# An attention and two-network kernel: the first queries come by rows, values are projected after the first scores, and the filling's third buffer serves up to pair 8

### Which function is being tuned?

```python
# q: (2, 12288, 128) f32, kv: (2, 384, 32, 128) f32, w_sr: (128, 128) f32
kv_pool = kv.reshape(B, H // r, r, W // r, r, C).mean(axis=(2, 4))   # r = 4
k = v = kv_pool.reshape(B, -1, C) @ w_sr                             # 768 keys
s = (q @ k.transpose(0, 2, 1)) / np.sqrt(C)
a = np.exp(s - s.max(-1, keepdims=True))
a /= a.sum(-1, keepdims=True) + 1e-09
x = (a @ v).reshape(B * S, D)              # 24576 tokens of 128
h = x @ w_in                               # 128 -> 2048
x = (h * np.cos(h)) @ w_out                # first network
h = x @ w2_in
out = (h * (1 / (1 + np.exp(-1.702 * h)))) @ w2_out   # second network
```

### Which lines change?

It has four parts. The first 512 queries come in one load by rows and TensorE transposes them into PSUM, in the place of four loads by 32-column blocks and VectorE's transpose. The values of batch 0 are projected after the first two score blocks, no longer beside each key tile, and their rounding and splitting move accordingly. In the filling the third `h1` buffer serves up to pair 8; `up2(0)` then waits for pair 8 and `up1(11)` for pair 9. ScalarE's roundings stand first in its slots, as VectorE's first split of x2 does; the first turns and the table load move ahead of the last attention step's copies, and the first `reduce_angle` ahead of VectorE's last attention split. In the last slots `store_y` stands between the halves of `lower_g2`.

```diff
--- before.py
+++ after.py
@@ -61,6 +61,7 @@
     DOWN2 = 14
+    THREE = UP2 - 1
     SLOTS2 = STEPS + DOWN2
@@ -93,6 +94,7 @@
 
+    q_first = q[0, 0:TOK, :].rearrange("(s p) c -> p s c", p=P)
     LOADS = P // BLK * 16
@@ -213,7 +215,8 @@
     k_ps = [banks(HT + t, TKEYS) for t in range(HT)]
-    v_ps = [banks(2 * HT + t % 2, TKEYS).rearrange("p (t c) -> p t c", c=C) for t in range(HT)]
+    v_ps = [banks(n, TKEYS).rearrange("p (t c) -> p t c", c=C) for n in (2 * HT, 2 * HT + 1, HT + 1)]
+    q_first_ps = banks(2 * HT + 1, TOK)
 
@@ -253,6 +256,7 @@
 
+    q_first_loaded = sem("q_first_loaded")
     q_loaded = [sem(f"q_loaded{n}") for n in range(2)]
@@ -305,7 +309,7 @@
 
-        return s % 3 if isinstance(s, int) and s < UP2 else p % 2
+        return s % 3 if isinstance(s, int) and s < THREE else (p + 1) % 2
 
@@ -345,11 +349,12 @@
 
+            load_rows(0)
+            sp.dma_start(q_blocks[0][:, :].rearrange("p (s c) -> p s c", c=C),
+                         q_first).then_inc(q_first_loaded, 16)
+            load_rows(1)
             sp.dma_start(w_sr_sb[:, :], w_sr).then_inc(w_sr_loaded, 16)
-            for k in range(3):
-                load_rows(k)
-            move_queries(0, 0)
-            for k in range(3, len(ROW_PIECES)):
+            for k in range(2, len(ROW_PIECES)):
                 load_rows(k)
@@ -606,14 +611,25 @@
 
+            def transpose_first():
+                pe.wait_ge(ident_made, 2)
+                pe.wait_ge(q_first_loaded, 16)
+                for j in range(SUB):
+                    w = slice(j * P, (j + 1) * P)
+                    last = nc.tensor.transpose(q_first_ps[:, w], q_blocks[0][:, w], ident[:, :])
+                last.then_inc(q_transposed, 1)
...
                                  start=True, stop=True).then_inc(k0_made, 1)
-                if t >= 2:
-                    pe.wait_ge(v0_split, t - 1)
+            def project_values(t):
+                at = t * TKEYS
                 for m in range(TKEYS // P):
@@ -624,7 +640,7 @@
                     pe.wait_ge(x1_split, c + 1)
-                if not (isinstance(s, int) and s < UP2):
+                if not (isinstance(s, int) and s < THREE):
                     pe.wait_ge(g1_ready, s * 2 - 2)
@@ -636,8 +652,13 @@
 
+            transpose_first()
             pe.wait_ge(row_mean_made, 3)
             for k, (t, w, n) in enumerate(ROW_PIECES):
+                if w == 0 and t > 0:
+                    if t == 1:
+                        pe.wait_ge(w_sr_loaded, 16)
+                    project_keys(t - 1)
                 pe.wait_ge(rows_summed, k + 1)
@@ -645,17 +666,13 @@
                     last.then_inc(rows_pooled, 1)
-                if w == 0 and t > 0:
-                    if t == 1:
-                        pe.wait_ge(w_sr_loaded, 16)
-                    project_keys(t - 1)
             project_keys(HT - 1)
-            pe.wait_ge(ident_made, 2)
             pe.wait_ge(q_lo_ready, 1)
...
             score(0, 1, 1, 0)
-            pe.wait_ge(v0_split, HT)
+            for t in range(HT):
+                project_values(t)
 
@@ -677,6 +694,8 @@
                         up1(i, i, 0)
+                    if b == 0 and static and s == 0:
+                        pe.wait_ge(v0_split, HT)
                     pe.wait_ge(probs_ready, s + (b * SB + 1))
@@ -734,7 +753,7 @@
                 elif isinstance(j, int) and j == 0:
-                    pe.wait_ge(g1_ready, 2 * UP2)
+                    pe.wait_ge(g1_ready, 2 * (THREE - 2))
                 else:
@@ -773,9 +792,9 @@
         def _(act):
-            def split_queries(c, n):
+            def split_queries(c, n, src=None):
                 act.wait_ge(q_transposed, c + 1)
-                nc.scalar.activation(q_hi[n][:, :], q_t[n][:, :], ACT.Copy,
+                nc.scalar.activation(q_hi[n][:, :], q_t[n][:, :] if src is None else src, ACT.Copy,
                                      scale=SCALE).then_inc(q_hi_ready, 1)
@@ -807,21 +826,30 @@
+            def round_values(t):
                 act.wait_ge(v0_made, t + 1)
...
 
+            split_queries(0, 0, q_first_ps)
             copy_tile(0)
-            split_queries(0, 0)
             round_keys(0)
...
             exponentials(0, 0, 0)
+            round_values(0)
             exponentials(1, 1, 1)
-            split_queries(1, 1)
+            round_values(1)
+            round_values(2)
+            def count_turns(i, p):
+                act.wait_ge(h1_ready, i + 1)
+                nc.scalar.activation(turns[p % 4][:, :], h1[buffer1(i, p)], ACT.Copy, bias=0.25,
+                                     scale=1.0 / (2 * math.pi)).then_inc(turns_ready, 1)
@@ -833,6 +861,9 @@
                                  else r + before // 2)
+                    if final and static and s == SB - 1:
+                        count_turns(0, 0)
+                        nc.scalar.activation(silu_probe[:, :], half_pi[:, :], ACT.Silu)
                     for h in range(2):
@@ -843,15 +874,12 @@
                         exponentials(s + (b * SB + 2), (j + 2) % SUB, (p + 2) % 4)
+                    if b == 0 and static and s == 0:
+                        split_queries(1, 1)
                     if j == 3 and not (final and static and c + 2 >= CB):
...
-            def count_turns(i, p):
-                act.wait_ge(h1_ready, i + 1)
-                nc.scalar.activation(turns[p % 4][:, :], h1[buffer1(i, p)], ACT.Copy, bias=0.25,
-                                     scale=1.0 / (2 * math.pi)).then_inc(turns_ready, 1)
 
@@ -876,29 +904,24 @@
 
-            count_turns(0, 0)
-            nc.scalar.activation(silu_probe[:, :], half_pi[:, :], ACT.Silu)
             for r, p in steps(act, SLOTS2, BODY, HEAD2, TAIL2):
...
                 c, evict = (p - DOWN1 - PAIRS) // PAIRS, p % PAIRS == DOWN1
-                first = static and r * BODY + p == DOWN1 + PAIRS
-                if evict and within(r, p, DOWN1 + PAIRS) and not first:
+                if evict and within(r, p, DOWN1 + PAIRS):
                     round_x2(r * 2 + c, c % 2)
...
                     gelu(r * BODY + (p - UP2 - 1), (p - UP2 - 1) % BODY)
-                filling = static and r * BODY + p < UP2
+                if static and r * BODY + p - 2 in BY_SCALAR:
+                    round_g1(r * BODY + p - 2)
+                filling = static and r * BODY + p < THREE
                 if filling and r * BODY + p > 0:
...
                     count_turns(r * BODY + p, p)
-                if first:
-                    round_x2(0, 0)
-                if static and r * BODY + p - 2 in BY_SCALAR:
-                    round_g1(r * BODY + p - 2)
 
@@ -929,15 +952,19 @@
+            def split_values(t):
...
 
-            def split_queries(c, n):
+            def split_queries(c, n, src=None):
                 dve.wait_ge(q_hi_ready, c + 1)
-                nc.vector.scalar_tensor_tensor(q_lo[n][:, :], q_t[n][:, :], SCALE,
+                nc.vector.scalar_tensor_tensor(q_lo[n][:, :], q_t[n][:, :] if src is None else src,
+                                               SCALE,
                                                q_hi[n][:, :].bitcast(F32), ALU.mult,
@@ -978,13 +1005,13 @@
 
-            for k in range(4):
+            for k in range(2):
                 sum_rows(k)
-            transpose_queries(0, 1)
+            split_queries(0, 0, q_first_ps)
+            for k in range(2, 4):
+                sum_rows(k)
             split_keys(0)
-            sum_rows(4)
-            split_queries(0, 0)
-            for k in range(5, len(ROW_PIECES)):
+            for k in range(4, len(ROW_PIECES)):
                 sum_rows(k)
@@ -1000,8 +1027,11 @@
             maximum(1, 1, 1)
-            transpose_queries(1, 1)
             invert_total(0, 0)
+            split_values(0)
+            invert_total(1, 1)
+            split_values(1)
+            split_values(2)
 
@@ -1011,13 +1041,18 @@
                         lower_probabilities(s + (b * SB - 1), (j - 1) % SUB)
-                    if not (final and static and s + 1 >= SB):
+                    if not (final and static and s + 1 >= SB) and not (b == 0 and static and s == 0):
                         invert_total(s + (b * SB + 1), (j + 1) % SUB)
...
                         maximum(s + (b * SB + 2), (j + 2) % SUB, p % 2)
+                    if b == 0 and static and s == 0:
+                        transpose_queries(1, 1)
+                    if b == 0 and static and s == 1:
+                        split_queries(1, 1)
                     if j == 2 and not (final and static and c + 2 >= CB):
-                        transpose_queries(p // SUB, r + (b * CB // 2 + 2))
-                    if j == 0 and not (final and static and c + 1 >= CB):
+                        transpose_queries(p // SUB, r + (b * CB // 2 + 1 + p // SUB))
+                    if j == 0 and not (final and static and c + 1 >= CB) and not (
+                            b == 0 and static and s == 0):
```

(31 more changed lines are left out.)

### What does the profiler show before the change?

The page is one execution under the profiler, slowest core; times in us unless marked ns, Lnnn a source line. Parts: engine busy times, 40 slices in busy tenths (PEclk is TensorE's granted clock), DMA queues, the critical chain, the costliest instruction groups (busy, mean ns, idle before and its releaser), DMA issues.

```text
span 2695.2 us, 42537 instructions
## 1 busy us (share of the span) xinstructions
PE 2660.4 (99%) x13342; PEld 2255.1 (84%) x13342; DVE 2097.1 (78%) x2773; ACT 1917.9 (71%) x2497; POOL 2028.6 (75%) x1904
## 2 busy tenths in 40 slices
PE   7999999999999999999999999999999999999999
PEld 6999999977888888888888888888888888888887
DVE  6888888876777777777777777777777777777775
ACT  4777777766776777777777777777777777777776
POOL 2887677558877778787878777787878787778773
PEclk9999999999999999999999999999999999999999
DMA  7323222200000000000000000000000000000000
GB/s 193 71 48 80 74 47 47 58 20 5 16 8 16 8 16 15 9 16 8 16 8 16 8 16 8 16 14 10 16 8 16 8 16 8 16 8 16 13 8 12
DMA packets 220708, 67.65 MB, mean 25 GB/s; under 512 B 204544, under 2 KB 204672, under 8 KB 219776
## 3 DMA queue, kind: packets, MB, share of 16 engines
q1 hardware_dynamic: 219616, 67.07, 11.0%
q10 hardware_dynamic: 1056, 0.13, 0.0%
HBM read 42.01 MB, written 25.17 MB: 25 GB/s over the span
## 4 chain that ended last, share of the span: by engine, by line
PE 97%; DVE 1%; ACT 1%; POOL 1%; issue 0%; SPq 0%; DMA 0%; ACTq 0%; POOLq 0%
PE psum L561 31%; PE psum L562 30%; PE psum L563 30%; PE psum L687 5%; POOL g_lo L546 0%; DMA kv_all<-in_kv 0%; SPq L345 0%; ACT turns L853 0%; DVE neg_max L954 0%; PE psum L644 0%; DVE g L1042 0%; ACT g L858 0%; POOL probs L483 0%; ACT g_hi L872 0%; ACT g_hi L865 0%
## 5 line engine op out<-in xcount | busy, mean ns | idle before, releaser
L546 POOL TENSOR_TENSOR g_lo<-g,g_hi 128x512 fp32r<-128x512 f32 x768 | 1123.7, 1464 | 75.3 <-ACT g_hi L872 14.9
L1049 DVE TENSOR_TENSOR g_lo<-g,g_hi 128x1024 fp32r<-128x1024 f32 (+1 forms) x396 | 598.4, 1511 | 433.0 <-ACT g L867 428.6
L543 POOL CAST g_hi<-g 128x512 fp32r<-128x512 f32 x754 | 531.8, 705 | 360.8 <-DVE g L1042 360.8
L865 ACT ACTIVATE g_hi<-psum 128x1024 fp32r<-128x1024 f32 (+1 forms) x396 | 397.8, 1005 | 435.7 <-PE psum L563 435.7
L561 PE MATMUL psum<-g_hi,w_lo 128*128 128x512 f32 x1536 | 600.3, 391 | 11.9 <-POOL g_lo L546 6.4
L561 PE MATMUL psum<-x_hi,w_lo 128*128 128x512 f32 x1536 | 602.7, 392 | 1.5 <-DVE g L1042 1.5
L563 PE MATMUL psum<-x_hi,w_hi 128*128 128x512 f32 x1536 | 598.5, 390 | 0.0
L562 PE MATMUL psum<-x_lo,w_hi 128*128 128x512 f32 x1536 | 598.4, 390 | 0.0
L562 PE MATMUL psum<-g_lo,w_hi 128*128 128x512 f32 x1536 | 598.1, 389 | 0.0
L563 PE MATMUL psum<-g_hi,w_hi 128*128 128x512 f32 x1536 | 598.1, 389 | 0.0
L1042 DVE TENSOR_TENSOR g<-psum,g 128x512 f32<-128x512 f32 x768 | 490.3, 678 | 0.1
(11 more groups left out here) (74 smaller groups left out, 3037.2 us busy)
## 6 DMA issues: line engine op xcount, KB each, us to landing
q_blocks<-in_q SPq DMA_DIRECT2D x192, 64.0 KB, 2.2
x_dram<-x_out SPq DMA_DIRECT2D x48, 256.0 KB, 2.2
x_raw<-x_dram SPq DMA_DIRECT2D x48, 256.0 KB, 2.8
out<-y_blocks SPq DMA_DIRECT2D x190, 64.0 KB, 2.3
kv_all<-in_kv SPq DMA_DIRECT2D x4, 1536.0 KB, 11.6
kv_all<-in_kv SPq DMA_DIRECT2D x5, 1024.0 KB, 7.3
w_raw<-in_moe_w_in SPq DMA_DIRECT2D x2, 1024.0 KB, 7.2
kv_all<-in_kv SPq DMA_DIRECT2D x2, 512.0 KB, 9.2
```

The source lines that it names most:

```text
L543: nc.gpsimd.tensor_copy(g1_hi[p % 4][:, t], g1[p % 4][:, t]).then_inc(g1_hi_ready, 1)
L546: nc.gpsimd.tensor_tensor(g1_lo[p % 4][:, t], g1[p % 4][:, t], g1_hi[p % 4][:, t].bitcast(F32), ALU.subtract).then_inc(g1_lo_ready, 1)
L865: nc.scalar.activation(g2_hi[p % 2][:, t], h2[buffer2(j)][:, t], ACT.Silu, scale=GELU)
L1049: nc.vector.tensor_tensor(g2_lo[p % 2][:, t], g2[p % 2][:, t], g2_hi[p % 2][:, t].bitcast(F32), ALU.subtract).then_inc(g2_lo_ready, 1)
```

### What were the times without the change?

| | |
|---|---|
| time, median of 3 runs | 2697.75 us |
| the profiled execution: its own time, its span | 2697.01 us, 2695.2 us |
| TensorE busy | 2660.4 us (99%) |
| TensorE weight loads busy | 2255.1 us (84%) |
| VectorE busy | 2097.1 us (78%) |
| ScalarE busy | 1917.9 us (71%) |
| GpSimd busy | 2028.6 us (75%) |
| chain that ended last, by engine | PE 97%, DVE 1%, ACT 1%, POOL 1% |

### Faster or slower?

New time over old: 0.9973, so close to no change.

The kernel changed takes 2689.56 us (median of 14 runs, 2689.16 to 2691.49), against 2696.93 us for the kernel before (14 runs, 2696.08 to 2698.66): a ratio of 0.9973, 95% interval 0.9966 to 0.9981, so 7.4 us or 0.27% faster. Nine of its runs lie at 2689.2 to 2689.7 us and five at 2691.2 to 2691.5 us; the profiled one, 2691.44 us, is one of the five, so leads read from its trace may be too small.

A forecast was written before the change was run, and what follows sets the result against it. TensorE was taken to set the time, with gaps at the start and where the networks fill. From 2697.75 us, terms of 3.5, 3, 1.5, 0.5 and 0.5 us gave 2688.75 us; predicted 2688.7 us, 8 in 10 between 2683.0 and 2695.5.

The forecast's parts named there:

- The first scores come some 5 us sooner.: At the start: queries by whole rows, without VectorE's transpose, bring the last row sum and first scores some 5 us sooner.
- The value projections give back 1.5 us, 3.5 us remain and are kept.: At the start: projections behind the first scores give back about 1.5 us; 3.5 us stay, TensorE being full from 50 us.
- The 4.2 us wait for the first network's rounded output mostly goes, 3 us, and the clock's fall halves, 1.5 us.: In the filling: rounding and splitting that output first saves 3 us; of 3.4 us lost to the clock, 1.5 us return.
- Roundings first return 0.5 us.: In the filling: earlier roundings return 1 to 2 us of 6.4 us of low-part waits, counted as 0.5 us.
- The loop named as a risk: Filling: turns behind waiting roundings, some 4.7 us in two slots of three; at worst 2703 us; slower given 0.07.
- The early first turns and table load give 0.5 us.: Early first count of turns and early table load: 0.5 us more gain.
- The third buffer freed after pair 8 removes a wait.: In the filling: network two's first up-projection no longer waits for pair 11, in the same gap; no size of its own.

The follow-up runs named there:

- the filling with the last slots: Only the change's filling and last slots put into the kernel before, with loads, first transposes and value projections as before: 2692.10 us, ratio 0.9980.
- The start alone: Only queries by rows and value projections after the first scores put into the kernel before, filling and last slots as before: 2694.44 us, ratio 0.9990.

### Why was the prediction right in its time and wrong in its steps?

The forecast was 2688.7 us, faster, and the kernel took 2689.56 us. It forecast 9.0 us of gain and 7.4 us came; part of the close match in time is luck, since the kernel before, 2697.75 us in the three runs known then, took 2696.93 us over 14. Several terms of the sum were wrong, and they offset each other.

The main cause of the gain is the filling with the last slots: alone they took the kernel from 2697.06 to 2692.10 us, 5.0 us, of which the traces give the filling 3.4 us and the last slots 1.0 us. The start alone took it to 2694.44 us, 2.6 us. Most of what the filling gains appears at one place: the down-projection of pair 8, the first that writes the next chunk's output, waited 4.16 us until the first network's output was split, and no longer does. There the changed kernel goes from 0.43 us behind (612.84 against 612.41 us) to 2.55 us ahead (615.57 against 618.12 us). It could not gain more, because a wait of 4.08 us had come in one product earlier.

- *The first scores come some 5 us sooner.* Right: 4.71 us in the trace, since the fourth row sum follows the third by 2.43 us and no longer by 4.09 us.
- *The value projections give back 1.5 us, 3.5 us remain and are kept.* Mis-sized, 2.6 us, and for a reason that the forecast did not have. The projections cost little for good: the lead over the kernel before was 2.93 us at the third score block (35.02 against 32.09 us) and again 4.35 us at the first transposes (37.68 against 33.33 us). It shrank two blocks later, where the change also moved the second queries' transpose and split behind other work of VectorE: TensorE waited 1.8 us for their low part, and in the profiled run (2691.44 us) its granted clock was 0.89 from 34 to 50 us, so that the network began only 1.03 us sooner. With the second queries prepared early the wait was gone, the clock 1.00, and the kernel took 2687.70 us.
- *The 4.2 us wait for the first network's rounded output mostly goes, 3 us, and the clock's fall halves, 1.5 us.* Wrong for the kernel as changed. Splitting first and freeing the buffer together removed that wait (with the buffer serving up to pair 11 it stood again at 3.30 us), but 4.08 us of waiting for the product of pair 9 came one product earlier, and the clock's fall stayed as large as before (3.4 us lost, granted clock 0.72 over 12 us).
- *Roundings first return 0.5 us.* Wrong in sign, and the step that failed most. The loop named as a risk, a rounding that waits for VectorE's product while the next turns wait behind it, was real and well sized: 4.7 us were forecast, and two such roundings start 4.46 us apart in the trace (603.91 and 608.37 us). But it was priced as a small loss against a gain in the low parts' waits. With the roundings put last again, and all else kept, the kernel took 2686.41 us, 3.2 us less; the late wait shrank from 4.08 to 0.77 us, the clock held 1.00, and the filling took 127.54 us against 131.07 us. Waits for low parts, which the roundings first were to shorten, rose only from 5.3 to 6.2 us (6.4 us in the kernel before). So what the forecast expected of the filling, 5.5 us, was in the change (134.51 to 127.54 us, 7.0 us), and the rounding order took half of it back.
- *The early first turns and table load give 0.5 us.* Nothing that shows: with them put back late, the kernel took 2689.87 us. They remove a 1.3 us wait early in the filling, but the later wait of 4.1 us absorbs that: the filling took 131.04 us without them and 131.07 us with them.
- *The third buffer freed after pair 8 removes a wait.* Right in direction in the traces: with the buffer serving up to pair 11 there were three waits of 3.30, 0.58 and 0.62 us in place of one of 4.08 us, the last of them the wait that the forecast named, ahead of the first up-projection of network two. The time, 2690.76 us, is 1.2 us longer, with ranges that overlap.
- *The last slots* were given no term. A wait of 0.8 us for the transposed output went, and the lead over the kernel before grew there from 4.53 to 5.49 us.

That ScalarE cannot take up turns that are ready while a rounding ahead of them waits is what the changed kernel's trace shows: turns ready to be taken up at 607.40 us were begun at 609.33 us, right behind a rounding that had waited 1.45 us. The Trainium skill, page "PSUM — Partial Sum Buffer", section "Engine vs sequencer instructions", says that the queues of ScalarE, VectorE and GpSimd are strict FIFO; the trace agrees.

Two things stay open. How much of the 7.0 us by which the filling shortens with the roundings last belongs to the rounding and splitting of `x2` (the first network's output) first and how much to the rest was not told apart, since that order was never undone alone; and the kernel with the roundings last and the second queries early was not tried.

### What carries over to other kernels?

An instruction put first in an engine's slot must have its input by then: if it waits for another engine's product, all that stands behind it, ready or not, waits too, and here that cost 3.2 us where the shorter path for its consumer was worth about 1 us. When one wait is removed in a stage that a loop of several engines paces, look for which wait ends last afterwards; here a gap of 4.16 us was replaced by one of 4.08 us, a 1.3 us head start vanished in it, and only another order within the loop closed it, to 0.77 us. A forecast that is nearly right in sum may hide errors that offset each other, and the variants with one part undone found 1.9 and 3.2 us that the change had given away.

### What was not expected of the hardware?

The clock's fall is not fixed by the length of the gap alone. In the changed kernel, 4.08 us without a matmul in the filling were followed at once by the lower level (matmuls of 512 columns at 0.63 us, granted clock 0.72 from 608 to 620 us); in the kernel with the second queries early a gap of 4.06 us at the same place was followed by matmuls at 0.50 us at first, and the granted clock of that window was 0.86, 1.7 us lost in place of 3.4 us. The waits of 1.8 to 1.9 us at the start went with a fall in the profiled runs of the changed kernel and of the start alone, and with none in those of three other kernels that have the same wait (with the third buffer up to pair 11, with the roundings last, with the first turns late). The profiled runs with that fall, 2691.44 and 2695.32 us, lie in the upper part of their kernels' ranges; but so does the profiled run with the third buffer up to pair 11, 2691.44 us, which has no such fall, so that this fall makes the upper part is not shown. The Trainium skill, page "TensorE: Matmul & The Clock Gate", section "What's actually happening", says that a clock gate is set by how busy TensorE has been recently; the traces agree in that each of the falls told of here came with a wait or right behind one.
